# A burst of filler matmuls per head pair, an earlier turn back, and one V load in place of two

**Profile.** The page is one execution under the profiler, slowest core; times in us unless marked ns, Lnnn a source line. Parts: engine busy times, 40 slices in busy tenths (PEclk is TensorE's granted clock), DMA queues, the critical chain, the costliest instruction groups (busy, mean ns, idle before and its releaser), DMA issues.

```text
span 947.3 us, 16973 instructions
## 1 busy us (share of the span) xinstructions
PE 915.9 (97%) x5582; PEld 772.9 (82%) x5583; DVE 422.2 (45%) x879; ACT 380.3 (40%) x746; POOL 171.4 (18%) x197
## 2 busy tenths in 40 slices
PE   6999999999999999999999999999789999999995
PEld 4777778777898998998998898998668888888883
DVE  4444444343665655555555555558763111111110
ACT  3444433442455544545445445457133222222221
POOL 5334434432122001001000100100211111111110
PEclk8555555555899999999999999999789999999998
DMA  8575576820110000000000000022052111111110
GB/s 153 102 149 120 104 148 124 139 52 16 45 45 1 34 1 1 33 0 0 33 0 0 33 0 0 34 90 89 34 177 80 33 44 44 43 44 45 39 39 12
DMA packets 89638, 51.70 MB, mean 55 GB/s; under 512 B 65920, under 2 KB 78720, under 8 KB 89600
## 3 DMA queue, kind: packets, MB, share of 16 engines
q1 hardware_dynamic: 86480, 41.26, 19.1%
q0 software_dynamic: 3120, 9.96, 3.1%
HBM read 41.77 MB, written 9.70 MB: 54 GB/s over the span
## 4 chain that ended last, share of the span: by engine, by line
PE 94%; DVE 2%; ACT 1%; issue 1%; POOL 1%; DVEq 0%; ACTq 0%; POOLq 0%
PE ps L1550 8%; PE ps L1552 7%; PE ps L1551 7%; PE ps L1440 7%; PE ps L1414 7%; PE ps L1413 7%; PE ps L1419 7%; PE ps L1442 7%; PE ps L1441 7%; PE ps L1360 4%; PE ps L1296 4%; PE ps L1353 3%; PE ps L1323 3%; PE ps L1373 2%; PE ps L1309 2%; PE ps L1341 2%
## 5 line engine op out<-in xcount | busy, mean ns | idle before, releaser
L799 ACT ACTIVATE Eb<-ps 128x384 f32<-128x384 f32 x96 | 47.2, 491 | 146.3 <-PE ps L1419 146.3
L1413 PE MATMUL ps<-xh,WA 128*128 128x384 f32 x288 | 98.5, 342 | 1.0 <-ACT xh L772 1.0
L1414 PE MATMUL ps<-xh,WA 128*128 128x384 f32 x288 | 99.3, 345 | 0.0
L1067 DVE TENSOR_SCALAR Tb<-Eb 128x384 f32<-128x384 f32 x96 | 35.4, 368 | 132.4 <-ACT Eb L799 132.3
L1440 PE MATMUL ps<-WA,gh 128*128 128x512 f32 x216 | 86.8, 402 | 0.0
L1442 PE MATMUL ps<-WA,gl 128*128 128x512 f32 x216 | 85.5, 396 | 0.0
L1441 PE MATMUL ps<-WA,gh 128*128 128x512 f32 x216 | 85.3, 395 | 0.0
L619 POOL TENSOR_TENSOR xl<-xT,xh 128x384 fp32r<-128x384 f32 x24 | 26.8, 1143 | 291.8 <-ACT xh L772 291.8
L808 ACT ACTIVATE Rb<-Tb 128x384 f32<-128x384 f32 x96 | 50.5, 526 | 64.0 <-DVE Tb L1069 64.0
L1077 DVE TENSOR_TENSOR Eb<-Eb,Rb 128x384 f32<-128x384 f32 x96 | 53.8, 560 | 32.8 <-ACT Rb L810 32.8
L1249 DVE TENSOR_TENSOR hTl<-ps,hTh 128x1024 fp32r<-128x1024 f32 x19 | 23.3, 1224 | 97.0 <-ACT hTh L862 97.0
(11 more groups left out here) (244 smaller groups left out, 1865.3 us busy)
## 6 DMA issues: line engine op xcount, KB each, us to landing
wsraw<-in_moe_w_dram SPq DMA_DIRECT2D x32, 256.0 KB, 3.4
qraw<-in_q_dram SPq DMA_DIRECT2D x32, 144.0 KB, 3.4
kraw<-in_k_dram SPq DMA_DIRECT2D x32, 144.0 KB, 3.7
vdraw<-in_v_dram SPq DMA_DIRECT2D x32, 144.0 KB
y_rows<-yrow SPq DMA_DIRECT2D x6, 768.0 KB, 3.6
vz<-in_v_dram SPq DMA_DIRECT2D x32, 128.0 KB
wraw<-in_moe_w_in_dram SPq DMA_DIRECT2D x12, 256.0 KB, 2.7
wraw<-in_moe_w_out_dram SPq DMA_DIRECT2D x12, 256.0 KB, 3.0
```

Source lines behind the costliest of these rows:

```text
L1413: pe.matmul(dst, hi, xh[:, kk, :], start=(kk == 0), stop=False)
L1414: pe.matmul(dst, lo, xh[:, kk, :], start=False, stop=False)
```

**Starting point.**

| what | value |
|---|---|
| median of 3 runs | 948.96 us |
| profiled execution | 949.07 us, span 947.3 us |
| TensorE (PE) busy | 915.9 us, 97% of the span |
| TensorE weight loads (PEld) | 772.9 us, 82% |
| VectorE (DVE) / ScalarE (ACT) / GpSimd (POOL) busy | 422.2 / 380.3 / 171.4 us |
| mean granted TensorE clock | 0.867 |
| TensorE's share of the chain that ended last | 94% |
| moved by DMA | 51.70 MB, 65,920 of 89,638 packets under 512 bytes |

**Task.**

```python
def attention(q, k, v):                      # 4 x 8 x 576 x 64
    q_d, k_d, v_d = means over groups of 4 positions          # 144 positions
    out_d = softmax(q_d @ k_d.T / 8) @ v_d, each row repeated 4 times
    out_local = softmax(where(|i - j| < 4, q @ k.T / 8, -1e9)) @ v
    return out_up + out_local

x = attention(...)                            # as 2304 x 512
h = x @ w_in                                  # 512 -> 2048
x = (h * tanh(softplus(h))) @ w_out           # 2048 -> 512
e = argmax(x @ w_gate + bias[modality]); gate = softmax(...)[e]
out = gate * (relu(x @ w1[e]) @ w2[e])        # 512 -> 1024 -> 512, tokens of expert e
```

**Patch.** Three edits. At the start of every step that begins a dense unit, TensorE issues four filler matmuls into the bank that the dense scores will then use, after the same wait that these scores have. The turn back of the unit three before moves ahead of the new scores. And the inner rows of V are loaded with one transfer per head in place of two (32 and 6 partitions), so that the semaphore counts 96 for each pair and not 128.

```diff
         WARM_BEFORE, WARM_AFTER = 14, 18
+        FILL = 4
...
-                    inner = v_inner[head + b * H]
-                    sp.dma_start(own[0:QL, 1:NL - 1, :], inner[0:QL]).then_inc(v_in[par], 16)
-                    sp.dma_start(own[QL:KL, 1:NL - 1, :], inner[QL:KL]).then_inc(v_in[par], 16)
+                    sp.dma_start(own[:, 1:NL - 1, :], v_inner[head + b * H]).then_inc(v_in[par], 16)
...
-                    pe.wait_ge(v_in[a.par], a.gen * 128 + 128)
+                    pe.wait_ge(v_in[a.par], a.gen * 96 + 96)
...
             def step(m, dn):
                 done = At(m, dn, VALUES)
+                a = At(m, dn, 0)
+                if a.on and a.kind == 0:
+                    wait(pe, shifted, a.u - 1)
+                    fill(DB, FILL)
                 if done.on:
                     times_v(done)
...
                 if a.on:
                     turn_probs(a)
+                if done.on:
+                    turn_back(done)
                 a = At(m, dn, 0)
                 if a.on:
                     scores(a)
-                if done.on:
-                    turn_back(done)
                 if nxt and dn % 2 == 0:
                     turn(nxt, 1)
```

**Effect.** Slower: a run takes 1.5% more time than it did.

With the change the kernel takes 963.47 us (median of 4 runs, 958.42 to 966.14) against 949.02 us before (4 runs); the ratio is 1.0146, 95% interval 1.0104 to 1.019. It is slower, by some 14 us. The profiled execution took 966.13 us, its span is 964.4 us, its mean granted clock 0.910 against 0.867. So TensorE's clock rose, and the kernel became slower all the same.

The account below looks back on a forecast made before the run. TensorE at a granted clock of 0.50 was taken to set the pace. Holding it warm for 14 pairs saves 62 us (887 us); three quarters of that, less some cold bursts, gives about 905 us, range 882 to 965.

Parts of the forecast that it names:

- the ways to a slower kernel that the prediction names: Attention stage: bursts too sparse to raise the clock from 0.50, kernel pays 27 us, 976 us; slower given 0.26.
- work with slack: Merged V load and earlier turn back, said to touch work with slack; given 0 to 3 us together.
- three quarters of a saving of 62 us: Attention stage held warm for 14 pairs saves 4.4 us each, 62 us; three quarters taken because the clock is lost at times.
- little waiting: Some waiting for normed results, counted with the burst (0.9 us) in lifting a full-clock pair from 8.5 to about 9.7 us.
- DMA's 8.5 us a pair: DMA time for a pair of heads in the attention stage, from a share of 0.6 of 14.1 us.
- TensorE's 9.7: TensorE's time in us for a pair of heads at full clock, with burst and some waiting, against 14.09 at half clock.
- The price of a burst: Four 512-column filler matmuls on TensorE's path: 1.7 us at half clock, 27 us over 16 pairs if nothing else changes.
- The worst case drawn from it: Attention stage: one 1.7 us burst in 14 us is too sparse, clock stays at 0.50, kernel pays 27 us: 976 us.
- this rival: Sparse bursts leave the attention stage's clock at 0.50 and cost 27 us, 976 us; slower given 0.26.

**Why the prediction was wrong.**

The forecast was 905 us, from 882 to 965, and faster with a chance of 0.70. The measured 963.47 us lies just inside the range, on the other side of the time before (949.02 us). That it falls inside the range is luck: the ways to a slower kernel that the prediction names are bursts that do not pay for themselves, and those are not what happened.

**The merged V load was dismissed, and it is the main cause.** The prediction gave the merged load and the earlier turn back 0 to 3 us together, as work with slack. This is the step that failed. The merged load alone, in the kernel before, made it 967.84 us against 949.11: 18.7 us slower (ratio 1.0192, interval 1.0171 to 1.0212). Put back as two transfers in the changed kernel, it gave 27.4 us back (963.47 to 936.04). The slack was there, but smaller than the cost: before, SyncE issued nothing for 6 us of each 14.09. What counts is how long SyncE is held behind the load: with the transfer of 38 partitions ahead of it, the small load of edge rows took 4.4 us to issue (median of 32), against 0.32 us behind the former parts of 32 and 6 partitions. Twice a pair this brings SyncE, which issues the loads of this stage in sequence, to 14.95 us a pair; TensorE needed 14.09 us at half clock. SyncE, which had not appeared among the engines of the chain, took 22% of it, and TensorE waited 23.3 us in all for loads of k between 20 and 220 us. With the merged load the attention stage ended at the same time with bursts and without (first product of the next stage at 251.0 and 251.7 us, against 233.9 us before), so a faster clock could not shorten it.

**Why that transfer is slow.** It is the spread over DMA engines, not the size. While the 38-partition transfer moved and SyncE stood at the issue behind it, the DMA share was 0.16 at 37 to 38 GB/s, near two of 16 engines. With the load cut into 19 and 19 partitions the share was 0.08 at 16 to 18 GB/s, near one engine, the issue behind each half still took 4.3 to 4.6 us, and the kernel took 1108.01 us. Cut into 32 and 6, the same number of transfers with the same bytes, it took 936.04 us. This is what the Trainium skill, DMA: Bandwidth & Descriptors, section "Why a DMA increments its semaphore by 16 and not by 1", lets one expect: a transfer is dealt to the largest number of engines, up to 16, that divides the slowest dimension of its source and of its destination. By that rule 38 gives 2, 19 gives 1, 32 gives 16 and 6 gives 6; the measured shares of 0.16 and 0.08 agree with 2 and 1, and no row here isolates the 32 or the 6. That the next issue is held until the few engines have taken most of their pieces is my reading of the times (304 pieces of 256 bytes an engine against 4.3 to 4.6 us, in both forms); the way in which it is held was not tested, nor whether the load could be issued last or from another engine at less cost.

**That bursts raise the clock was right; how long it holds was overrated.** The prediction took the clock to be raised by most bursts and lost only at times, and counted on three quarters of a saving of 62 us. With the bursts alone the kernel took 929.34 us, 19.8 us less than before; with the earlier turn back as well, 936.04 us, 13.1 us less by the medians. So even without the load, 905 us was some 24 to 31 us too low. Two terms were mis-sized. The mean clock from 40 to 220 us was 0.76 with bursts and earlier turn back, not near 1, and in the kernel with bursts alone it stood at 0.50 from 120.5 to 142 us through two bursts. And at the faster clock TensorE ran into its suppliers: in that stretch of 180 us it idled 21.5 us, behind loads of k, pooled V from GpSimd and normed results. The prediction allowed for little waiting. It compared DMA's 8.5 us a pair with TensorE's 9.7 and found that it fits, but transfers come in clusters: in the kernel with bursts alone TensorE waited 3.18 us for one load of k while the DMA share stood above 1.

**The price of a burst was about right.** Four fillers were put at 1.7 us at half clock and took 1.9 us. The worst case drawn from it, 976 us with the clock at half throughout, did not occur: the clock in the changed kernel was 0.68 from 40 to 220 us. That the time came out slower is not this rival come true, since the bursts by themselves won time. But since SyncE set the pace in the changed kernel, the bursts and the new order together were worth only 4.4 us there (967.84 with the load alone, 963.47 with all three, timed in two sessions).

**The earlier turn back** brings TensorE waits of up to 0.8 us for VectorE's normed rows of the pooled attention, 5.9 us in all from 20 to 220 us. The two kernels that differ in it alone stand at 936.04 and 929.34 us with overlapping intervals of their ratios. Whether it costs anything on the whole is not settled.

**What to carry to other kernels.**

Before two transfers are merged, look at how many DMA engines the first dimension of the new one can be dealt to. After it, look at the issue times on that queue, of the merged line and of the line behind it: here the merged load issued in 0.25 us and the next one in 4.4. A long issue on the engine that feeds all loads is a serial cost, even with the DMA engines nearly idle (a share of 0.16 here). When several edits come as one change, the one that looks like tidying needs its own sum, since here it outweighed a gain of 13 us. And an engine that gets a faster clock gains only down to its next supplier, so size the gain from that supplier's time in its busiest stretch, not from its mean (here the DMA engines had a mean share near 0.6 and stretches above 1).

**What the runs showed of the hardware that was not expected.**

Behind a transfer of 152 KB over 38 partitions the next issue took 3.3 to 5.9 us, and behind one of half that size over 19 partitions 3.4 to 5.7 us (the first half) and 4.2 to 5.0 us (the second). The 152 KB themselves issued in 0.25 us and the first half in 0.24 us (medians). Behind a transfer of 128 KB over 32 partitions the next issue took 0.33 us (median).

The clock does not follow the bursts one for one. In the kernel after it rose between 132 and 133 us, almost 9 us after the last burst had ended (1.89 us from 122.07 us). The view by stretch of that kernel:

```profile
131.00:132.00 1.00, 1.00 (x9) 0.63 (x6) 0.76 (x1) 0.00 (x0) 1.00 (x2) 0.50 0.21 47
132.00:133.00 1.00, 1.00 (x10) 1.00 (x10) 0.00 (x0) 0.27 (x2) 1.00 (x2) 0.62 0.16 36
133.00:134.00 1.00, 0.82 (x13) 0.68 (x11) 0.28 (x2) 0.57 (x3) 0.73 (x2) 1.00 0.16 36
```

And in the attention stage of the kernel before, without bursts, 180 us in which TensorE was busy all the time never brought it above 0.50. Here busy time in a profile did not tell whether the clock would be granted.
